# One block of small score matmuls is placed later inside a mixing region

## What was changed

In the loop over regions 10 to 31, the scores of tile n + 1 are issued after step 3 instead of step 1, right before the values of tile n. The transposes stay after step 1. Eight tiles are concerned (n + 1 = 15, 16, 17 and 19 to 23). The scores that the last region of a batch computes (r = 7) stay where they were.

```diff
@@ -929,11 +929,12 @@
                     if i == 1:
                         if tile:
                             transposes(n)
-                        if tile and r < TILES - 1:
-                            scores(n + 1)
                         if r == REGIONS - 1 and n - 1 < NT:
                             scores(n - 1)
                     if i == 3:
+
+                        if tile and r < TILES - 1:
+                            scores(n + 1)
                         if tile:
                             values(n)
                         if 1 <= r <= TILES and n - 1 < NT:
```

## What the kernel has to compute

```python
# attention, for each chunk c of 32 queries; keys are 8 + 16 + 32 + 8 = 64 rows
scores = scale * np.matmul(q_c, k_full.transpose(0, 1, 3, 2))
scores = scores - np.max(scores, axis=-1, keepdims=True)
a = np.exp(scores)
a = a / (np.sum(a, axis=-1, keepdims=True) + 1e-09)
out[:, :, c_start:c_end] = np.matmul(a, v_full)
...
# mixer
theta = x @ w_theta
zr, zi = x * np.cos(theta), x * np.sin(theta)
y = np.einsum('ts,bsd->btd', w_tok_r, zr) + np.einsum('ts,bsd->btd', w_tok_i, zi)
u = x + y
```

## Baseline

| what | value |
| --- | --- |
| median of three runs | 717.26 us (716.78 to 717.35) |
| the profiled execution's own time | 715.43 us |
| its span in the profile | 713.6 us |
| TensorE matmul busy | 690.7 us, 97% |
| VectorE, ScalarE, GpSimd busy | 468.0, 315.6, 220.9 us |
| mean granted clock of TensorE | 0.995 of full speed |
| TensorE in the chain that ended last | 87% |
| score matmuls (L773) | 1536, median 216 ns, last start 280.4 us |
| waits of TensorE named from 168 to 300 us | 0.5 us for a_x (L1140), 0.3 us for u_o (L1184) |
| waits of TensorE named from 290 us to the end | none |
| VectorE in one region: product into zf (L1164) | start 281.46, 1.23 us |
| VectorE after it: edge fill of the scores (L1100) | start 282.77 |

### Profiler output for the unedited kernel

How to read it: one execution, slowest core, us unless ns; L and a number is a source line. 1 busy time by engine, 2 the same in 40 slices (tenths; PEclk the granted TensorE clock), 3 DMA queues, 4 the chain that set the end, 5 groups by cost and what they waited for, 6 DMA issues and landing times.

```text
span 713.6 us, 15843 instructions
## 1 busy us (share of the span) xinstructions
PE 690.7 (97%) x6600; PEld 645.4 (90%) x6600; DVE 468.0 (66%) x675; ACT 315.6 (44%) x462; POOL 220.9 (31%) x254
## 2 busy tenths in 40 slices
PE   4798999999999999999999999999999999999998
PEld 3577988888989898999998999989999899998998
DVE  3589646685545645365586858777697767977474
ACT  3568347886755366553442513134141341313400
POOL 1999301123453235518651211110211202022010
PEclk9999999999999999999999999999999999999999
DMA  8975155557654865459968687742768329591082
GB/s 336 356 261 191 67 170 190 187 170 222 199 188 138 271 208 165 138 187 335 398 248 315 256 294 251 250 171 77 273 218 274 124 88 318 181 314 61 14 302 88
DMA packets 57325, 151.56 MB, mean 212 GB/s; under 512 B 5424, under 2 KB 36912, under 8 KB 52784
## 3 DMA queue, kind: packets, MB, share of 16 engines
q1 hardware_dynamic: 43296, 79.90, 32.4%
q0 software_dynamic: 13968, 70.79, 28.3%
HBM read 113.58 MB, written 37.09 MB: 211 GB/s over the span
## 4 chain that ended last, share of the span: by engine, by line
PE 87%; ACT 3%; DVE 3%; DMA 3%; issue 2%; POOL 1%; DVEq 0%; ACTq 0%; POOLq 0%
PE ps L946 16%; PE ps L947 16%; PE ps L948 16%; PE ps L835 8%; PE ps L837 8%; PE ps L836 8%; PE ps L823 3%; PE ps L825 3%; PE ps L824 3%; PE ps L797 2%; PE ps L773 2%; DMA a_qk<-in_qk 1%; PE ps L808 1%; DMA w_stage<-in_tok 1%; PE ps L783 1%
## 5 line engine op out<-in xcount | busy, mean ns | idle before, releaser
L835 PE MATMUL ps<-tok_h,z_h 128*128 128x384 f32 x384 | 133.2, 347 | 2.8 <-DVE z_l L1173 2.4
L837 PE MATMUL ps<-tok_h,z_l 128*128 128x384 f32 x384 | 129.5, 337 | 0.0
L836 PE MATMUL ps<-tok_l,z_h 128*128 128x384 f32 x384 | 129.1, 336 | 0.0
L835 PEld LDWEIGHTS ps<-tok_h,z_h 128*128 128x128 f32 x384 | 72.6, 189 | 6.3 <-issue 3.2
L836 PEld LDWEIGHTS ps<-tok_l,z_h 128*128 128x128 f32 x384 | 72.7, 189 | 0.6
L837 PEld LDWEIGHTS ps<-tok_h,z_l 128*128 128x128 f32 x384 | 72.5, 189 | 0.0
L734 POOL DMA_DIRECT2D ring_w<-sg_dram x28 | 15.0, 537 | 145.5 <-PE ps L948 121.6
L948 PE MATMUL ps<-ring_w,v_op_l 128*128 128x384 f32 x168 | 56.1, 334 | 0.0
L946 PE MATMUL ps<-ring_w,v_op_h 128*128 128x384 f32 x168 | 56.1, 334 | 0.0
L947 PE MATMUL ps<-ring_w,v_op_h 128*128 128x384 f32 x168 | 56.1, 334 | 0.0
L1844 ACT ACTIVATE x_op_h<-hu 128x768 fp32r<-128x768 f32 x16 | 13.6, 848 | 84.5 <-DVE hu L1500 84.5
(11 more groups left out here) (167 smaller groups left out, 1765.2 us busy)
## 6 DMA issues: line engine op xcount, KB each, us to landing
ring_w<-sg_dram POOLq DMA_DIRECT2D x28, 1152.0 KB, 5.9
a_qk<-in_qk SPq DMA_DIRECT2D x24, 768.0 KB, 5.5
a_v<-in_v SPq DMA_DIRECT2D x24, 520.0 KB, 5.3
ring_w<-ch_dram POOLq DMA_DIRECT2D x21, 512.0 KB, 4.3
ring_w<-wo_dram POOLq DMA_DIRECT2D x16, 512.0 KB, 4.7
sg_dram<-ring_w SPq DMA_DIRECT2D x21, 384.0 KB, 8.1
u_o<-xT_dram SPq DMA_DIRECT2D x32, 192.0 KB, 3.8
uT_dram<-u_o SPq DMA_DIRECT2D x32, 192.0 KB, 3.9
```

The source lines that it names most:

```text
L835: nc.tensor.matmul(o, z_h[:, s, d], tk_h[:, w], start=(s == 0), stop=False)
L836: nc.tensor.matmul(o, z_h[:, s, d], tk_l[:, w], start=False, stop=False)
L837: last = nc.tensor.matmul(o, z_l[:, s, d], tk_h[:, w], start=False, stop=(s == 2 * TILES - 1))
```

## Timing with the edit

The kernel needs nearly the same time, 0.26% less.

| | before | after |
| --- | --- | --- |
| median, 14 runs each, side by side | 717.54 us (716.68 to 718.45) | 715.75 us (714.0 to 716.44) |
| ratio, with its 95% interval | | 0.9974 (0.9967 to 0.9981) |
| the profiled execution, its span | 715.43, 713.6 us | 715.82, 714.0 us |
| TensorE matmul busy | 690.7 us | 689.5 us |
| last transposes ahead of region 10 (start) to the values of region 21 (start) | 167.13 to 293.91, 126.78 us | 169.92 to 294.64, 124.72 us |

The kernel is faster by 0.26%, 1.9 us, which is clear of the measurement's uncertainty. The two profiled executions alone would say nothing of it, since the one of after is 0.4 us longer. The change begins only in region 10, and the last transposes ahead of that region already start 2.8 us later in after (169.92 us, before 167.13 us). From there to the values of region 21 after gains 2.06 us.

The account below looks back on a forecast made before the run. TensorE was taken to bound the kernel where the change acts, so its shorter stream shortens the time. Seven times 0.20 us, with nothing from region 16, is 1.4 us saved: 715.9 us expected, between 715.2 and 717.1 us.

Parts of the forecast that it names:

- the sum: Changed regions: 0.18 + 0.02 = 0.20 us saved in each of seven, 1.4 us in all; region 16 nothing.
- TensorE bounds these regions: Regions where the change acts: the change in TensorE's stream length is the change in time, unless a new wait appears.
- The price of going from the transposes into the scores, and the entrance that the scores take over: Each region: 0.18 us saved behind the transposes, 0.02 us on the first big matmul; scores take over the values' 0.10 us entrance.
- The values follow them in the same shape, which I take as free: Junction of scores and values after step 3: the values follow the scores at no cost for changing shape.
- Region 16 gives nothing: Region 16: its last transposes wait 0.49 us for VectorE, so what is saved ahead is waited there; gain nothing.
- No new wait on the softmax: Next tile's softmax: starts hardly later in most regions, VectorE being busy until 282.69 us; result needed only next region.
- The rival that would have made the kernel slower: Later softmax and ScalarE queue: values or transposes wait 0.3 us in each of eight regions, about 719.7 us; slower had 0.07.

## Afterwards

### Why the prediction was right, and where it was not

The change puts the next tile's 64 score matmuls directly in front of this tile's 64 value matmuls, in eight regions of the mixer. 715.9 us were forecast, in a range from 715.2 to 717.1 us, and 715.75 us were measured, 1.9 us (0.26%) less than the kernel before; the sum had 1.4 us. A gain of more than 0.2% had been given a chance of 0.43, a smaller change 0.50.

**The main cause.** TensorE pays when it changes between big matmuls (128*128) and small ones (64*32). With the scores directly ahead of the values one pair of changes disappears from each region, and 0.32 us with it. With the scores moved to a place of their own among big matmuls, one step of six big matmuls ahead of the values, the kernel took as long as before (ratio 1.0007, 0.9994 to 1.0021, and the changed regions 126.84 us against 126.78 us). With the order of the two blocks reversed, the second still started 0.66 us after the first, and the changed regions took 125.46 us although the values then waited for their operand in five of them. So it is the junction that brings the time, not a later softmax and not the distance from the transposes alone.

**TensorE bounds these regions: right.** What TensorE's stream lost, the time lost: 2.06 us in the trace from the last transposes ahead of the first changed region to the values behind the last one, 1.9 us by the medians.

**The price of going from the transposes into the scores, and the entrance that the scores take over: right.** The next start after the transposes came 0.36 us later instead of 0.53 us, the first big matmul was 0.02 to 0.03 us shorter, and the scores were entered in 0.27 us, as the values had been.

**"The values follow them in the same shape, which I take as free": mis-sized.** This was meant to say that the block of scores goes on costing its 0.79 us and the junction adds nothing. But 0.79 us was the distance from a first score to the first *big* matmul, and contained 0.13 us of leaving the small shape. Ahead of the values the block cost 0.66 us (0.65 to 0.68 us in each of the eight regions, in two traces of the changed kernel); with the scores computed twice in a row, both blocks together took 1.28 us to the first value and not 1.45 us. So a full region gained 0.17 + 0.02 + 0.13 = 0.32 us where the sum had 0.20 us, 2.2 us over seven regions where it had 1.4 us.

**Region 16 gives nothing: right in the sum, incomplete in the way.** VectorE sets its end. Its transposes at the end had waited 0.49 us for VectorE; after the change they showed no such wait, but step 3 (of 0 to 5) waited 0.42 us for the split of its operand. From the first to the last transposes of the region it is 7.26 us before, after, and with this region's scores put back alone, which left the kernel's time as after (716.14 us beside 718.21 us).

**No new wait on the softmax: right, but less firmly founded than it seemed.** The reason given was that VectorE is still busy with another product when the scores are done. So it is in region 20, where the softmax began 3.59 us after the transposes before and after the change. In region 17 VectorE is idle then, and the maximum of the scores moved from 1.43 to 3.53 us behind the transposes. The rival that would have made the kernel slower begins with just that; but its result is needed only in the next region, and TensorE waited for it nowhere (the region took 11.61 us instead of 11.94 us).

**What was not in the sum: gaps inside small matmuls.** In the changed kernel one of the eight stretches of scores and values took 0.24 us longer in one profile (region 12) and 0.31 us in another (region 10), and one took 0.53 us longer in region 10 of the kernel in which only region 16's scores were put back, with no semaphore wait in the rows. Before the change, with the scores by themselves, and with the values ahead of the scores, no region had one in its profile. It takes back 0.24 to 0.31 of 2.2 us.

**How much of the closeness was luck.** The forecast came within 0.2 us of the measured time while its gain was a quarter too small. The term that was mis-sized by 0.12 us a region is worth 0.8 us; the gaps, which were not in the sum, took back 0.2 to 0.3 us of it, and the kernel before measured 717.54 us beside the changed one where the forecast had started from 717.26 us.

### What to carry to other kernels

When small matmuls are woven between big ones, count the changes of shape and not the small matmuls: here a block of 64 that stood alone between big ones cost 0.32 us more than one joined to another small block, and moving it from the transposes to a place of its own gained nothing. Read the cost of a block from its start to the start of what follows in the same shape; the distance to a block of another shape contains the leaving, and is saved when two blocks are joined. When two blocks are joined, put in front the one whose operands are ready first: with the values in front, 0.15 us went into waiting for their copy in five of seven regions.

### What the runs showed of the hardware

TensorE can stop for 0.2 to 1.9 us inside a series of small matmuls with no semaphore wait in the profile ("issue"). With 64 more small matmuls in each of eight regions these gaps added up to 4.1 us, nearly as much as the matmuls themselves (4.9 us). They did not follow the length of a run alone: with the added matmuls moved away from the values, the gaps behind the 16th value of region 19 (0.91 us, then 1.38 us) and the 22nd value of region 20 (1.89 us, then 0.82 us) stayed at the same instruction, and only their length changed. Other gaps of the two kernels lay in different regions.

A place in the stream points to how the instructions come to the engine. Small matmuls use them up fast: a weight load and a matmul each 0.63 / 64 us, some 10 ns, beside 174 ns for a pair with 384 columns. The profile's DMA queue for instructions moved 45 packets of 0.74 MB in all, 16.4 KB each, before and after, and 49 packets of 0.80 MB with 512 matmuls and their weight loads more: four packets for 1024 instructions, 256 in each. The Trainium skill, "Runtime: NRT & Kernel Launch", section "Instruction fetch mechanics", says that an engine's instructions are refilled in blocks of 16 KiB, 256 instructions, and that crossing from one to the next is mostly hidden. The trace agrees on the size of the blocks.

The eight traces, of seven kernels, tie the gaps to these packets. They hold eleven gaps of 0.2 us or more inside small matmuls behind the first 60 us. Counted in all of TensorE's instructions, waits included, they lie a multiple of 256 from each other, within one instruction. And in all eleven TensorE goes on 1.3 to 1.5 us after an instruction packet has landed (us from the start of the span; five of the eleven are shown):

| kernel, region | last small matmul ahead of the gap | packet landed | next one |
| --- | --- | --- | --- |
| changed, 12 | 200.19 | 199.09 | 200.39 |
| scores doubled ahead of the values, 19 | 275.75 | 275.41 | 276.87 |
| scores doubled ahead of the values, 20 | 289.19 | 289.87 | 291.30 |
| scores doubled and alone, 19 | 279.65 | 279.93 | 281.25 |
| scores doubled and alone, 20 | 293.89 | 293.41 | 294.94 |

So the same place stopped for a different time because the packet landed earlier or later against the stream. At the other 293 places of this kind, one for each packet, TensorE came 1.38 us or more after the landing, but for one time at 1.02 us, and had no gap. In the kernel before the closest was 1.82 us. These crossings were hidden, as the page has it; the eleven were not.

The packet does not bring the instructions that come next. After the last one had started (533.5 us in the kernel before) TensorE still ran 2042 instructions, so the supply is about eight packets ahead. What the gaps show is that TensorE does not pass one of these places before an earlier transfer has landed. It can be a problem only where 256 instructions pass in little more time than a packet needs: from the start of the packet to the next matmul it was 2.25 to 2.94 us in the eleven gaps, and a doubled block of scores, 256 instructions, takes 1.28 us. This rests on times that coincide: no run changed the supply of instructions by itself, and why a packet starts late in one kernel and not in another stays open.
